# The last tile's heads and experts in pairs as one unit, and another order at the stage ends

### What does this kernel compute?

```python
B, S, H, D, E = 4, 576, 8, 64, 4
# 1: q, k, v (B, H, S, D); rel = query position - key position
s = q @ k.T / 8 - slope[h] * abs(rel)      # masked unless 0 <= rel < 128
x = concat_heads(softmax(s) @ v)           # (B, S, 512)
h = relu(x @ w_in)                         # (B, S, 1024)
u, v = h[..., :512], h[..., 512:]
vn = (v - mean(v)) / sqrt(var(v) + 1e-6)
# 2: along the sequence
g = u * (w_spatial @ vn + b_spatial[:, None])
x = g @ w_out
# 3: four experts, the best two of the gate per token
w = softmax over the two largest of x @ w_gate
for e in range(E):
    a = softmax(causal((x @ wq[e]) @ (x @ wk[e]).T / 8))
    out += w[..., e] * (a @ (x @ wv[e]) @ wo[e])
```

### Which lines change?

In stage 1 the last tile's units are pairs of heads, in stage 3 pairs of experts: the even one has partitions 0 to 63, the odd one 64 to 127. In stage 1 the two score products write to the two halves of a bank. In stage 3 the queries of the last tile lie in 128 columns, zero in the other's half, so that the products of both experts add up in one bank. One bias, exponential, maximum, scaling and transpose then serves both. In the order of work: the last tile's values come third in stage 3 and the routing weights are made for three tiles first and two later; the weights' first part moves ahead of the first maxima; the last output product of a batch element moves behind the first transposes of the next one; scores of the next element start one step earlier; in stage 1 two `u_product` calls move between the last steps and the fourth tile's `v_product` behind them.

```diff
-W3 = [(i, range(e, e + 1)) for i in range(NT) for e in range(E)]
+W3 = [(i, es) for i in range(NT)
+      for es in ((range(0, 2), range(2, 4)) if ORDER3[i] == NT - 1 else [range(e, e + 1) for e in range(E)])]
-U1, U3 = NT * H, NT * E
+U1, U3 = (NT - 1) * H + HP, len(W3)
+R3 = [range(w, w + 2) for w in range(0, 2 * E, 2)] + [range(w, w + 1) for w in range(2 * E, U3)]
-PART3 = ((0, 2), (2, NT))
+PART3 = ((0, 3), (3, NT))
+AT3 = [ORDER3.index(t) for t in range(NT)]
...
+def units1(g):
+    i, hs = G1[g]
+    if i < NT - 1:
+        return [(i * H + h, h) for h in hs]
+    return [(i * H + hs[0] // 2, hs[0])]
...
+        def q_columns(e, a):
+            c = HALF * a
+            if a == 0 or e % 2 == 0:
+                return [(c, c + HALF, c)]
+            return [(c, S - LAST, c), (S - LAST, S, S)]
...
             def scores1(b, m):
-                        last = nc.tensor.matmul(bank[:, S1_BANKS[odd], w * j:w * j + w], q1_flat[half, at:at + P],
-                                                k1[half, k, k0:k0 + w], start=True, stop=True)
+                        to = bank[:, S1_BANKS[odd], w * j:w * j + w] if qb < NT - 1 else bank[half, S1_BANKS[j], 0:w]
+                        last = nc.tensor.matmul(to, q1[half, k, tok(qb)], k1[half, k, k0:k0 + w], start=True, stop=True)
...
             def transpose1(b, g):
-                transposes(b, g, G1, ORDER1, s1_sd, H, ring, SLOTS1, s1_t, keys1(ORDER1[G1[g][0]]))
+                i = G1[g][0]
+                keys = keys1(ORDER1[i])
+                pe.wait_ge(s1_sd, NG1 * b + g + 1)
+                for n, (u, h) in enumerate(units1(g)):
+                    for j, kb in enumerate(keys):
+                        k, c = rows(kb), P * (len(keys) * n + j)
+                        last = nc.tensor.transpose(bank[0:k, 2 + g % 2, c:c + P], ring[:, u % SLOTS1, P * j:P * j + k], ident[:])
+                last.then_inc(s1_t, 1)
...
                 def scores3(w):
+                    columns = tok(qb) if r == P else slice(S - LAST, S + LAST)
                     for c0 in range(0, n, 512):
                         ks = slice(c0, min(n, c0 + 512))
-                        nc.tensor.matmul(to, q3[:, e, tok(qb)], k3_hi[:, e, ks], start=True, stop=False)
-                        nc.tensor.matmul(to, q3[:, e, tok(qb)], k3_lo[:, e, ks], start=False, stop=True)
+                        for e in es:
+                            for k3 in (k3_hi, k3_lo):
+                                nc.tensor.matmul(bank[:, at + c0 // 512, 0:ks.stop - c0], q3[:, e, columns], k3[:, e, ks],
+                                                 start=(e == es[0] and k3 is k3_hi), stop=(e == es[-1] and k3 is k3_lo))
+                    if r == P:
+                        to, mask = bank[:, at, n - P:n], causalr
+                    else:
+                        to, mask = bank[:, at + 1, 0:LAST], causal_last
+                    nc.tensor.matmul(to, identr[:], mask[:], start=False, stop=True, skip_group_check=True).then_inc(s3_sc, 1)
...
                 def u_product(i):
+                    if i == 0:
+                        pe.wait_ge(s1_bi, U1 * (b + 1))
...
                 for m in range(ND1):
-                    if m + AHEAD1 < ND1 and (first or m):
+                    if 2 <= m and m + AHEAD1 < ND1:
                         scores1(b, m + AHEAD1)
                     transpose1(b, 2 * m)
                     transpose1(b, 2 * m + 1)
-                    if m >= 2:
+                    if m == 0 and not first:
+                        out_product(b - 1, NT - 1)
+                    if m < 2 and (first or m):
+                        scores1(b, m + AHEAD1)
+                    if 2 <= m < ND1 - 2:
                         for k in (0, 1) if m % 2 == 0 else (2, 3):
                             v_product(m // 2 - 1, k)
+                    if m >= ND1 - 2:
+                        u_product(m - (ND1 - 2))
                     values1(2 * m)
                     values1(2 * m + 1)
-                for i in range(5):
+                for k in range(KT):
+                    v_product(NT - 2, k)
+                for i in range(2, 5):
                     u_product(i)
...
                 v3_product(0)
                 v3_product(1)
+                v3_product(NT - 1)
                 for w in range(4):
                     scores3(w)
                 qk_product(4)
+                qk_product(5)
                 scores3(4)
                 scores3(5)
-                qk_product(5)
+                qk_product(6)
                 scores3(6)
                 scores3(7)
+                qk_product(7)
                 v3_product(2)
-                qk_product(6)
-                qk_product(7)
                 v3_product(3)
-                v3_product(4)
                 for m in range(ND3):
                     transpose3(2 * m)
                     transpose3(2 * m + 1)
                     for w in units3(m):
                         scores3(w)
+                    if more and m >= ND3 - 3:
+                        if m == ND3 - 3:
+                            pe.wait_ge(s3_ex, U3 * (b + 1))
+                        scores1(b + 1, m - (ND3 - 3))
                     for i in range(NT - 1):
                         if m == DEND3[i] + 1:
-                            out_product(i)
-                    if more and m >= ND3 - 2:
-                        if m == ND3 - 2:
-                            pe.wait_ge(s3_ex, U3 * (b + 1))
-                        scores1(b + 1, m - (ND3 - 2))
+                            out_product(b, i)
                     values3(2 * m)
                     values3(2 * m + 1)
-                if more:
-                    scores1(b + 1, 2)
-                out_product(NT - 1)
+                if not more:
+                    out_product(b, NT - 1)
...
+                nc.vector.memset(q3[:, 0:E:2, S:S + LAST].bitcast(F32), 0.0)
+                nc.vector.memset(q3[:, 1:E:2, S - LAST:S].bitcast(F32), 0.0)
                 for i in range(4):
                     low_qk(i)
+                top2_a(0)
                 for w in range(4):
                     max3(w)
-                top2_a(0)
+                top2_b(0)
                 reciprocal3(0)
```

### What did one profiled run look like?

How to read it: one execution, slowest core, us unless ns; L and a number is a source line. 1 busy time by engine, 2 the same in 40 slices (tenths; PEclk the granted TensorE clock), 3 DMA queues, 4 the chain that set the end, 5 groups by cost and what they waited for, 6 DMA issues and landing times.

```text
span 535.0 us, 11081 instructions
## 1 busy us (share of the span) xinstructions
PE 509.0 (95%) x4038; PEld 430.9 (81%) x4038; DVE 305.6 (57%) x1162; ACT 283.6 (53%) x848; POOL 207.4 (39%) x391
## 2 busy tenths in 40 slices
PE   5999999998999999999999999999999999999896
PEld 3776997697867779998776779999776778999784
DVE  4887632266766761247767762336866773236763
ACT  4785532345567853244567763335467773234563
POOL 3567332023334563332334563252343465061241
PEclk8899999999999999999999999999999999999999
DMA  7916320003110060002310041002301000001011
GB/s 213 297 55 177 120 80 1 0 20 115 41 31 21 2 178 1 1 1 71 103 31 22 2 135 44 0 1 45 110 28 44 1 2 1 1 1 24 22 41 50
DMA packets 31291, 28.53 MB, mean 53 GB/s; under 512 B 5827, under 2 KB 23747, under 8 KB 31237
## 3 DMA queue, kind: packets, MB, share of 16 engines
q1 hardware_dynamic: 31236, 27.82, 17.6%
HBM read 20.74 MB, written 4.72 MB: 48 GB/s over the span
## 4 chain that ended last, share of the span: by engine, by line
PE 83%; DVE 9%; ACT 5%; issue 3%; DVEq 0%
PE bank L1105 16%; PE bank L1106 14%; PE bank L1107 14%; PE bank L1092 7%; PE bank L1164 5%; PE bank L1136 5%; PE bank L1121 4%; PE bank L1308 4%; PE bank L1328 3%; PE bank L1294 3%; PE bank L1295 2%; DVE ring L771 2%; DVE neg L929 1%; ACT p L687 1%; PE bank L1111 1%
## 5 line engine op out<-in xcount | busy, mean ns | idle before, releaser
L443 POOL TENSOR_SCALAR ring<-ring,r 128x256 f32<-128x256 f32 (+2 forms) x160 | 74.4, 477 | 83.4 <-DVE r L783 83.1
L519 POOL TENSOR_SCALAR p<-p,r,wgt 128x128 f32<-128x128 f32 (+4 forms) x80 | 51.5, 649 | 119.1 <-DVE r L783 81.1
L544 ACT ACTIVATE ring<-ring,neg 128x256 f32<-128x256 f32 (+2 forms) x160 | 74.9, 471 | 10.8 <-DVE neg L771 10.4
L687 ACT ACTIVATE p<-bank,neg 128x128 f32<-128x128 f32 (+4 forms) x80 | 44.8, 566 | 49.5 <-DVE neg L929 49.5
L771 DVE CUSTOM_DVE_ANT_0 ring<-bank,bias 128x256 f32<-128x256 f32 (+2 forms) x160 | 54.0, 377 | 23.1 <-PE bank L1092 22.8
L1092 PE MATMUL bank<-k,q 64*128 64x256 f32 (+2 forms) x320 | 42.1, 384 | 6.5 <-DVE neg L771 6.5
L929 DVE TENSOR_REDUCE neg<-bank 128x1 f32<-128x128 f32 (+4 forms) x80 | 40.3, 536 | 7.0 <-PE bank L1297 6.2
L491 POOL TENSOR_TENSOR g_lo<-uT,g_hi 128x288 fp32r<-128x288 f32 x32 | 25.4, 815 | 43.8 <-ACT g_hi L656 43.8
L1164 PEld LDWEIGHTS bank<-pt,v_in 128*64 128x64 f32 x576 | 28.4, 137 | 16.4 <-issue 13.8
L1136 PE MATMUL bank<-ident,ring 128*128 128x128 f32 (+1 forms) x288 | 41.1, 284 | 0.2 <-POOL ring L443 0.2
L1092 PEld LDWEIGHTS bank<-k,q 64*128 64x128 f32 x320 | 26.8, 193 | 16.8 <-issue 12.0
(11 more groups left out here) (147 smaller groups left out, 1357.2 us busy)
## 6 DMA issues: line engine op xcount, KB each, us to landing
v_in<-v SPq DMA_DIRECT2D x16, 256.0 KB, 4.1
out<-o_sb SPq DMA_DIRECT2D x16, 256.0 KB, 2.0
q<-qT SPq DMA_DIRECT2D x15, 256.0 KB, 4.7
k<-kT SPq DMA_DIRECT2D x14, 256.0 KB, 5.4
w_in_raw<-w_in SPq DMA_DIRECT2D x2, 1024.0 KB, 8.2
w_cat_raw<-wcat SPq DMA_DIRECT2D x1, 1544.0 KB, 7.0
w_spatial_raw<-wsT SPq DMA_DIRECT2D x1, 1152.0 KB, 10.5
k_hi<-k_hi SPq DMA_DIRECT2D x8, 144.0 KB, 2.4
```

What stands on the lines that cost most here:

```text
L443: last = nc.gpsimd.tensor_scalar(p, p, r1[0:r, i % 2, h:h + 1], 0.0, ALU.mult, ALU.add)
L519: nc.gpsimd.tensor_scalar(p, p, r3[0:r, i % 2, e:e + 1], wgt[0:r, qb, e:e + 1], ALU.mult, ALU.mult).then_inc(s3_sd, 1)
L544: nc.scalar.activation(x, x, ACT.Exp, bias=neg1[0:r, u % SLOTS1:u % SLOTS1 + 1], scale=-1.0, accum_out=sum1[0:r, i % 2, h:h + 1]).then_inc ...
L687: nc.scalar.activation(p3[0:r, w % P3_SLOTS, 0:n], src, ACT.Exp, bias=neg3[0:r, w % 4:w % 4 + 1], scale=1.0, accum_out=sum3[0:r, i % 2, e: ...
```

### What were the times without the change?

| | |
|---|---|
| median of three runs | 536.88 us |
| the profiled execution | 536.79 us, span 535.0 us, granted clock 0.994 |
| TensorE matmuls busy | 509.0 us (95%), 4038 instructions |
| VectorE | 305.6 us (57%), 1162 |
| ScalarE | 283.6 us (53%), 848 |
| GpSimd | 207.4 us (39%), 391 |
| chain that ended last | PE 83%, DVE 9%, ACT 5%, issue 3% |

### Faster or slower?

The edit saved 1.6% of the run time.

The changed kernel takes 529.22 us (median of four runs, 526.52 to 530.38) against 537.24 us beside it (536.75 to 537.59). The ratio is 0.9844, with a 95% interval of 0.9805 to 0.9883. The time was forecast at 524.3 us with a range of 519.5 to 529.5 us, so it lies at the upper end of the range. The four runs spread over 3.9 us where those of before spread over 0.8 us, and that spread is part of the story. The profiled execution is the slowest of the four (530.38 us), so what the profile shows lost at the start is more than the median lost.

What follows compares the result with a forecast made beforehand. The prediction took TensorE to bound the kernel wherever the change acts. From 536.9 us it took 9.1 (transposes), 0.5 (mask products) and 3.0 (idle time), giving 524.3 us, with a range of 519.5 to 529.5 us.

Steps and rivals of the forecast that it cites:

- TensorE bounds the kernel wherever the change acts: At every place the change touches: TensorE busy 509.0 of 535.0 us, so work taken from it shortens the run almost fully.
- the two mask products: Mask products of the last tile: eight fewer in all, at 0.06 us each, so 0.5 us off.
- The price of a transpose: Last tile, stages 1 and 3: 72 fewer transposes at about 0.126 us each, so 9.1 us off.
- The waits: TensorE idle time at seam, end of stage 1 and causal entry: 10.6 us, a quarter to a third expected back, 3 us.
- The way to a slower kernel: TensorE reaches waits earlier, moved work delays buffer-freeing copies: 3 us new waits per batch element, 539.3 us; chance of slower 0.04.

### Why the kernel came out faster, but by less than forecast

**The gain is TensorE's.** It was said that TensorE bounds the kernel wherever the change acts. That holds for the middle elements; where it did not, in the first one, is told below. In the middle of the run one batch element takes 120.93 us instead of 124.07 us. With every transpose of the last tile made twice it takes 122.77 us; with only the end of stage 1 in its old order 122.02 us; with only the seam in its old order 121.07 us. So the saved transposes bring 1.8 us, the new end of stage 1 brings 1.1 us and the seam 0.1 us, together 3.0 of the 3.1 us. The remaining 0.1 us fits the two mask products, which no run took alone; nor did any run take away the lighter work of VectorE, ScalarE and GpSimd. TensorE's own times agree: between the same points of a middle element it is busy 1.90 us less (120.29 to 118.39 us) and idle 1.28 us less (3.79 to 2.51 us). The main cause of the shorter time is the pairing: half the transposes of the 64-query tile are gone.

**The price of a transpose was a quarter too high.** The forecast took 9.1 us off for 72 transposes, at 0.126 us each, by dividing the chain's bursts (1.24 us for ten, 1.02 us for eight) by their number. Such a burst also holds what does not shrink with the number: ten took 1.24 us and five take 0.70 us, which is 0.108 us for each one taken away. Doubling them in the kernel gave 0.101 us each, so 7.3 us in all.

**The waits: more than expected in each element, and elsewhere.** About 3 us of some 10.6 us of idle time were expected back, 0.75 us in each of four elements, spread over the seam, the end of stage 1 and the causal entry. The middle elements give back 1.28 us. With the end of stage 1 put back alone an element takes 1.1 us more, since input products that wait for nothing now stand where one would wait 0.8 us for VectorE's low part of the newest tile. With the seam put back alone it takes 0.1 us more. At the entry the time from the start of stage 3 to its first transposes hardly moved (23.01 to 22.91 us), but the wait for VectorE behind them went from 1.10 to 0.61 us; no run took the entry alone. So the single parts are sure to some tenths of a us only.

**What the sum had no term for is the first batch element.** It was taken to gain like the others, and in the profiled run, the slowest of four, it lost 3.84 us up to the first transposes of stage 3: 2.11 us before stage 2 and 1.84 us in it, less 0.11 us gained behind it. This is the step that failed, and it has two parts. First, the third and fourth score products went behind the first transposes there too, and TensorE came back to full speed only near 25 us of the profiled run, against 16.9 us before. Eight transposes that start at 17.46 us take 1.97 us, where eight at full speed take 1.09 us. In five profiles with the new order at the start the first input product starts at 24.04 to 25.84 us, in two with the old order at 22.08 and 22.11 us. With the old order in this element alone the kernel took 527.01 us against 528.77 us of the changed one beside it. With the new order kept and six dummy matmuls, which make nothing that is used, in the 2.6 us gap behind the first scores, full speed was there from 9.0 us, the first input product started at 21.42 instead of 25.84 us, and the kernel took 526.29 us. So the loss goes with the clock: at full speed the new order is not the slower one. The medians alone would not show it, as the ranges overlap (525.62 to 528.43 us with the dummy matmuls, 526.35 to 529.66 us without). Second, in stage 2 TensorE waits 1.58 us for ScalarE's last rectified tiles. ScalarE stands 4.3 us waiting for VectorE, which still splits `w_spatial`, a thing that only this element does. With the old end of stage 1 this stretch took 35.30 us instead of 37.15 us. The new end of stage 1 thus costs 1.85 us once and gains 1.1 us in the second, third and fourth element; whether it gains in the first cannot be told, as the clock came back at another time there. With it put back alone the kernel took 531.73 us, 3.0 us more by the medians and 1.9 us more by the profiled spans (529.8 and 527.9 us).

**The low level of the clock came after a wait, and outlasted it.** The Trainium skill, in "Advanced Engine Details and Errata", section "Clock Domains", says that the array's clock is gated to 1.2 GHz when idle. The trace agrees with the level and with what came first: after TensorE had waited 2.63 us in one piece, and been busy for 2.37 of the 5 us from 5 to 10 us, the granted clock was 0.50, the 1.2 GHz level of 2.4 GHz, from 10 to 25 us, and bursts there took 1.7 to 1.8 times as long. It does not show an idle engine at that level: TensorE was busy for 3.87, 4.57 and 4.55 us of these three stretches of 5 us. The kernel before has the same wait and the same fall; what the new order changed is how late the clock came back.

**The way to a slower kernel did not come.** It was priced at 3 us of new waits in each element. The middle elements have less idle time than before. Its mechanism is there, but small: with the pairs and the old end of stage 1 the wait in that place was 0.82 us, where it was 0.51 us before the change. The first one has 1.85 us in stage 2, and the clock there is a cost of another kind.

With these sizes the sum is 537.2 - 7.3 (transposes) - 0.5 (masks, not measured alone) - 4.4 (end of stage 1, taken for all four elements) - 0.4 (seam) + 1.85 (wait in the first stage 2) = 526.5 us. The median of 529.2 us leaves 2.7 us, or 1.6 us if the end of stage 1 gains in three elements only. That rest is not measured; it is of the size of the first element's clock, as the two kernels that had the clock back earlier took 1.8 and 2.5 us less than the 528.8 us of the repeated one.

That the time came out within the range, 0.3 us from its upper end, owes something to luck. The transposes were priced 1.8 us too high and the waits of the steady part 1.8 us too low (3.0 against 4.8 us), and these two cancel; what is left of the 4.9 us between forecast and result is the first element, and 0.3 us by which the kernel before was slower beside it.

### What carries over to other kernels?

Where a tile fills only half the partitions, stack two independent ones: what counts on TensorE is that one transpose serves both. Price a saved instruction by what a burst loses when it gets shorter, or by doubling it in the kernel, not by the burst divided by its number. Before a reordering is applied to every pass of a loop, look at the first pass by itself, where loads, one-time preparation and a low clock change which order is best; a few dummy matmuls in an early gap can be worth as much as the order.

### What the chip showed that was not expected

Adding work made the kernel no slower and, by the profile, faster: with six dummy matmuls of 2.13 us in all the median was 526.29 us instead of 528.77 us (ranges that overlap; the kernels before beside them took 536.83 and 536.99 us), the profiled span 524.5 instead of 527.9 us, and the first stage 2 started at 66.56 instead of 70.19 us.

The same program also comes back to full speed at different times: near 25 us in one profile and near 20.5 us in the other, with 0.7 us between their spans, and a spread of 3 to 4 us between runs that is about 1 us for the kernel before (0.8 to 1.2 us) and 0.9 us with its starting order. The spread goes with the mean granted clock of each run. The changed kernel took 530.38 us at 0.983, 528.59, 528.90 and 528.95 us at 0.990, 526.52 us at 0.996 and 526.35 us at 0.997. The kernel with the doubled transposes took 537.72 us at 0.984, 535.86 us at 0.990, 534.43 to 534.51 us at 0.993 and 0.994, 533.47 us at 0.996 and 533.15 us at 0.997. A mean of 0.983 is an estimated 18 us at half speed, one of 0.997 an estimated 3 us, so some 15 us more at half speed go with 4 us more of time; in the profiles they lie ahead of 25 us. Runs recorded at 1.000 do not fit this order (529.55 and 529.66 us of the changed kernel).

The reason is that the recorded clock is not always right. In the repeated run of the changed kernel the windows give 1.00, and the timeline of the same stretch has bursts at half speed:

```profile
15.00:20.00 5.00, 4.57 (x32) 3.28 (x30) 2.01 (x13) 2.34 (x9) 1.65 (x4) 1.00 1.06 277
```

```profile
18.07 1.97 PE L1165 MATMUL bank<-ident,ring 128*128 128x128 f32 x8
19.97 1.10 PE L1124 MATMUL bank<-k,q 64*128 64x128 f32 x8
21.00 0.66 PE L1203 MATMUL bank<-pt,v_in 128*64 128x128 f32 x8
```

The Trainium skill, in "TensorE: Matmul & The Clock Gate", section "Seeing it yourself", warns that the records of the gate have been seen to be unreliable on trn2. This run agrees: the length of bursts of a known size is the safer measure.
